# Two feed-forward layers after an attention: the second layer moved into the program of the first

### Which function is being tuned?

```python
def _attn_ref(q, k, v, tau):            # 4 batches, 8 heads, 576 x 64
    scores = scale * np.matmul(q, k.transpose(0, 1, 3, 2))
    thresh = np.max(scores, axis=-1, keepdims=True) - tau
    scores = np.where(scores >= thresh, scores, -1000000000.0)
    attn = softmax(scores)              # written out in the original
    return np.matmul(attn, v)

def _moe_ref(x, w_in, w_out):           # x 2304 x 512, w_in 512 x 2048
    r = np.maximum(x @ w_in, 0.0)
    return (r * r) @ w_out

def _moe2_ref(x, w_in, w_out):          # same sizes, its own weights
    h = x @ w_in
    sp = np.where(h > 20.0, h, np.log1p(np.exp(np.minimum(h, 20.0))))
    return (h * np.tanh(sp)) @ w_out
```

### Which lines change?

The second layer's steps become slots of the same program, behind those of the first layer, without a barrier. The attention's buffers are given back in the allocator, and the second layer's take their place. The hidden tiles of the second layer use the four banks of the scores and transposes; its accumulators take three of four banks in turn, moving on by three with each block. x1 has two split sets, the second of which lies on the first layer's. The raw weights of the second layer are staged in `y2`, the later output tile, in place of `probs`. Exponential, logarithm and Newton results are written in place. The split of the next block's x1 is spread over four slots within a block, and a block's output is stored in three transfers in place of one. The diff is cut to its core; `second_layer` is removed whole.

```diff
--- before.py
+++ after.py
 BEGIN = [41, 59, 77, 95, 113, 131, 148, 164, 180]
 BESIDE = 6
 STEP_AT = {BEGIN[b] + f + (f // 8 if b < BESIDE else 0): (b, f) for b in range(NB1) for f in range(FT)}
-SLOTS = BEGIN[-1] + FT + LAG2 + 1
...
 NB = TOK // TB
+TT = TB // P
 LEAD = 3
 HRING = 4
 GRING = 4
+BEGIN2 = BEGIN[-1] + FT
+SLOTS = BEGIN2 + NB * FT + LEAD + 1
...
+def second_step_at(s):
+
+    return s - BEGIN2 if 0 <= s - BEGIN2 < NB * FT else None
+
...
+        tau1 = sb("tau1", [P, 1])
+
+        attention = ExitStack()
+
+        def early(name, shape, dt=F32):
+            return attention.enter_context(nc.sbuf_tensor(name, shape, dt))
...
+        q_raw = early("q_raw", [P, SEQ])
+        k_raw = early("k_raw", [P, SEQ])
...
+        probs = early("probs", [P, PRING, SEQ])
...
+        attention.close()
+        x1_raw = sb("x1_raw", [P, DT, TB])
+        x1_hi0 = sb("x1_hi", [P, DT, TB], F32R)
+        x1_lo0 = sb("x1_lo", [P, DT, TB], F32R)
+        g2_hi = sb("g2_hi", [P, GRING, TB], F32R)
+        g2_lo = sb("g2_lo", [P, GRING, TB], F32R)
+        g2 = sb("g2", [P, 2, TB])
+        capped = sb("capped", [P, 2, TB])
+        num = sb("num", [P, 2, TB])
+        h_num = sb("h_num", [P, 2, TB])
+        inv = sb("inv", [P, 2, TB])
+        ratio = sb("ratio", [P, 2, TB])
+        y2 = sb("y2", [P, 4, DM])
+        two = sb("two", [P, 1])
+
+        def second_half(x):
+            return x[:, :, :, :].rearrange("p u t n -> p (u t n)")[:, 0:DT * TB].rearrange("p (t n) -> p t n", t=DT)
+
+
+        x1_hi = [x1_hi0[:, :, :], second_half(x_hi)]
+        x1_lo = [x1_lo0[:, :, :], second_half(x_lo)]
...
         def w2_raw(f):
-            return probs[:, :, :].rearrange("p t k -> p (t k)")[:, f % 2 * 2 * DM:(f % 2 + 1) * 2 * DM]
+            return y2[:, f % 2 * 2:f % 2 * 2 + 2, :].rearrange("p t n -> p (t n)")
...
+        hidden2 = [scores[:, 0, 0:TB], scores[:, 1, 0:TB], pT[:, 0:TB], pT[:, 512:512 + TB]]
+
+        banks = [outs, hidden, acc[0], acc[1]]
+
+        def acc2(b, t):
+            return banks[(TT * b + t) % 4]
...
-        READ_AT[BEGIN[-1] + FT + 1] = NB1 - 1
+        READ_AT[BEGIN[-1] + FT + 2] = NB1 - 1
+
+        SPLIT2_AT = {BEGIN2 + FT * (b - 1) + 5 + t: (b, t) for b in range(NB) for t in range(DT)}
+        READ2_AT = {BEGIN2 + FT * (b + 1) + LEAD: b for b in range(NB)}
...
             def load_second_weights(f):
                 if f == 0:
-                    sp.wait_ge(pT_ready, TILES)
+                    for parity in range(2):
+                        sp.wait_ge(stored[parity], stored_up_to(4 * PAIRS, parity))
                 if f >= 2:
                     sp.wait_ge(w2_split, f - 1)
...
+            def load_x1(b):
+
+                sp.wait_ge(y_stored, 16 * -(-(b + 1) * TB // TB1))
+                if b > 0:
+                    sp.wait_ge(x1_split, DT * b)
+                sp.dma_start(x1_raw[:, :, :],
+                             x1.rearrange("(t p) n -> p t n", p=P)[:, :, b * TB:(b + 1) * TB]
+                             ).then_inc(x1_loaded, 16)
+
+            def store_out(b):
+                for t in range(TT):
+                    if t == 1:
+                        sp.wait_ge(acc2_read_dve, b + 1)
+                    else:
+                        sp.wait_ge(acc2_read_act, 2 * b + (1 if t == 0 else 2))
+                    rows = slice(b * TB + t * P, b * TB + (t + 1) * P)
+                    sp.dma_start(out[rows, :], y2[:, t, :]).then_inc(out_stored, 16)
...
+                if s == BEGIN[-1] + 2:
+                    load_x1(0)
                 if s in SECOND_AT and SECOND_AT[s] + 2 < FT:
                     load_second_weights(SECOND_AT[s] + 2)
+                if s in READ2_AT:
+                    store_out(READ2_AT[s])
+                k = second_step_at(s)
+                if k is not None and k % FT == 3 and k // FT + 1 < NB:
+                    load_x1(k // FT + 1)
             sp.wait_ge(y_stored, 16 * NB1)
+            sp.wait_ge(out_stored, 16 * TT * NB)
...
+            def low_second(k):
+                pool.wait_ge(g2_high, k + 1)
+                pool.tensor_tensor(g2_lo[:, k % GRING, :], g2[:, k % 2, :], g2_hi[:, k % GRING, :].bitcast(F32),
+                                   ALU.subtract).then_inc(g2_split, 1)
...
+                if s == BEGIN[-1]:
+
+                    pool.wait_ge(out_summed, 4 * PAIRS)
+                    pool.memset(two[:, :], 2.0).then_inc(two_ready, 1)
+                k = second_step_at(s - 1)
+                if k is not None:
+                    low_second(k)
...
+            def high_x1(b, t):
+                act.wait_ge(x1_loaded, 16 * (b + 1))
+                if b == 1:
+                    act.wait_ge(hidden_ready, STEPS)
+                if b >= 2:
+                    act.wait_ge(hidden2_ready, FT * (b - 1))
+                copy(x1_hi[b % 2][:, t, :], x1_raw[:, t, :]).then_inc(x1_high, 1)
+
+            def exponential_of(k):
+                act.wait_ge(capped_ready, k + 1)
+                act.activation(capped[:, k % 2, :], capped[:, k % 2, :], ACT.Exp).then_inc(e_ready, 1)
+
+            def high_second(k):
+                act.wait_ge(g2_ready, k + 1)
+                if k >= GRING:
+                    act.wait_ge(g2_used, k + 1 - GRING)
+                copy(g2_hi[:, k % GRING, :], g2[:, k % 2, :]).then_inc(g2_high, 1)
+
+            def invert_denominator(k):
+                if k == 0:
+                    act.wait_ge(two_ready, 1)
+                act.wait_ge(num_ready, k + 1)
+                act.activation(inv[:, k % 2, :], num[:, k % 2, :], ACT.Ln, bias=two[:, 0:1]).then_inc(log_ready, 1)
+                act.wait_ge(log_ready, k + 1)
+                act.activation(inv[:, k % 2, :], inv[:, k % 2, :], ACT.Exp, scale=-1.0).then_inc(inv_den_ready, 1)
+
+            def read_acc2(b):
+                if b > 0:
+                    act.wait_ge(out_stored, 16 * TT * b)
+                act.wait_ge(acc2_done, 2 * b + 1)
+                copy(y2[:, 0, :], acc2(b, 0)[:, :]).then_inc(acc2_read_act, 1)
+                act.wait_ge(g2_used, FT * (b + 1))
+                copy(y2[:, 2, :], acc2(b, 2)[:, :]).then_inc(acc2_read_act, 1)
...
                     high_second_weights(SECOND_AT[s])
+                if s in READ2_AT:
+                    read_acc2(READ2_AT[s])
+                k = second_step_at(s)
+                if k is not None:
+                    exponential_of(k)
+                if second_step_at(s - 1) is not None:
+                    high_second(second_step_at(s - 1))
+                if k is not None:
+                    invert_denominator(k)
+                if s in SPLIT2_AT:
+                    high_x1(*SPLIT2_AT[s])
 
...
+            def low_x1(b, t):
+                dve.wait_ge(x1_high, DT * b + t + 1)
+                dve.tensor_tensor(x1_lo[b % 2][:, t, :], x1_raw[:, t, :], x1_hi[b % 2][:, t, :].bitcast(F32),
+                                  ALU.subtract).then_inc(x1_split, 1)
+
+            def cap(k):
+                dve.wait_ge(hidden2_ready, k + 1)
+                dve.tensor_scalar(capped[:, k % 2, :], hidden2[k % HRING], 20.0, None, ALU.min
+                                  ).then_inc(capped_ready, 1)
+
+            def numerator(k):
+                dve.wait_ge(e_ready, k + 1)
+                e = capped[:, k % 2, :]
+                dve.scalar_tensor_tensor(out=num[:, k % 2, :], in0=e, scalar=2.0, in1=e, op0=ALU.add, op1=ALU.mult
+                                         ).then_inc(num_ready, 1)
+                dve.wait_ge(num_ready, k + 1)
+                dve.tensor_tensor(h_num[:, k % 2, :], hidden2[k % HRING], num[:, k % 2, :], ALU.mult
+                                  ).then_inc(h_num_ready, 1)
+
+            def finish(k):
+
+                r = k % 2
+                dve.wait_ge(inv_den_ready, k + 1)
+                dve.scalar_tensor_tensor(out=ratio[:, r, :], in0=num[:, r, :], scalar=2.0, in1=inv[:, r, :],
+                                         op0=ALU.add, op1=ALU.mult).then_inc(ratio_ready, 1)
+                dve.wait_ge(ratio_ready, k + 1)
+                dve.scalar_tensor_tensor(out=ratio[:, r, :], in0=ratio[:, r, :], scalar=2.0, in1=inv[:, r, :],
+                                         op0=ALU.subtract, op1=ALU.mult).then_inc(newton_ready, 1)
+                dve.wait_ge(newton_ready, k + 1)
+                if k >= 2:
+                    dve.wait_ge(g2_split, k - 1)
+                dve.scalar_tensor_tensor(out=g2[:, r, :], in0=ratio[:, r, :], scalar=-1.0, in1=h_num[:, r, :],
+                                         op0=ALU.mult, op1=ALU.mult).then_inc(g2_ready, 1)
+
+            def read_acc2(b):
+                if b > 0:
+                    dve.wait_ge(out_stored, 16 * TT * b)
+                dve.wait_ge(acc2_done, 2 * b + 2)
+                dve.tensor_copy(y2[:, 1, :], acc2(b, 1)[:, :]).then_inc(acc2_read_dve, 1)
...
                     low_second_weights(SECOND_AT[s])
+                if s in READ2_AT:
```

(231 more changed lines are left out.)

24 lines of the change are left out of this document (removed).

### What did one profiled run look like?

The page is one execution under the profiler, slowest core; times in us unless marked ns, Lnnn a source line. Parts: engine busy times, 40 slices in busy tenths (PEclk is TensorE's granted clock), DMA queues, the critical chain, the costliest instruction groups (busy, mean ns, idle before and its releaser), DMA issues. The chain is left out here.

```text
span 1229.6 us, 21330 instructions
## 1 busy us (share of the span) xinstructions
PE 1123.3 (91%) x7472; PEld 1049.8 (85%) x7472; DVE 803.6 (65%) x2014; ACT 645.3 (52%) x1205; POOL 593.1 (48%) x642
## 2 busy tenths in 40 slices
PE   4777769999999999999999999769999999999997
PEld 3655669999999999999999999669898888989896
DVE  5777777676767766767640102457787878777785
ACT  3555556655656565656553334545454555555453
POOL 4555467867686767776754444412221222222121
PEclk9888889999999999999999999979999999999999
DMA  4332342212231212211111203510100001010000
GB/s 120 106 98 85 85 126 55 57 48 57 57 86 33 73 38 69 72 52 54 28 28 35 70 1 94 181 52 1 52 0 19 32 0 51 0 51 0 26 0 26
DMA packets 72899, 65.04 MB, mean 53 GB/s; under 512 B 25456, under 2 KB 58224, under 8 KB 72816
## 3 DMA queue, kind: packets, MB, share of 16 engines
q1 hardware_dynamic: 68064, 59.27, 16.9%
q10 hardware_dynamic: 4752, 4.72, 1.1%
HBM read 49.81 MB, written 14.16 MB: 52 GB/s over the span
## 5 line engine op out<-in xcount | busy, mean ns | idle before, releaser
L106 PE MATMUL hidden<-x_hi,w_hi 128*128 128x256 f32 (+1 forms) x960 | 292.8, 305 | 22.6 <-DVE x_lo L886 18.0
L107 PE MATMUL hidden<-x_lo,w_hi 128*128 128x256 f32 (+1 forms) x960 | 292.3, 304 | 0.0
L108 PE MATMUL hidden<-x_hi,w_lo 128*128 128x256 f32 (+1 forms) x960 | 291.7, 304 | 0.0
L835 POOL TENSOR_TENSOR g_lo<-g,g_hi 128x384 fp32r<-128x384 f32 x96 | 97.9, 1020 | 323.5 <-ACT g_hi L844 323.5
L106 PEld LDWEIGHTS hidden<-x_hi,w_hi 128*128 128x128 f32 x960 | 181.5, 189 | 27.0 <-DVE x_lo L886 18.2
L541 DVE TENSOR_SCALAR_CACHE_REDUCE s_neg<-scores 128x576 f32<-128x576 f32 x144 | 108.2, 751 | 127.2 <-PE scores L655 127.1
L107 PEld LDWEIGHTS hidden<-x_lo,w_hi 128*128 128x128 f32 x960 | 181.3, 189 | 3.3
L463 ACT ACTIVATE probs<-s_neg,neg_top 128x576 f32<-128x576 f32 x144 | 111.9, 777 | 133.5 <-DVE s_neg L541 133.5
L108 PEld LDWEIGHTS hidden<-x_hi,w_lo 128*128 128x128 f32 x960 | 181.6, 189 | 0.0
L387 POOL TENSOR_SCALAR probs<-probs,inv_sum,flat 128x576 f32<-128x576 f32 x144 | 126.5, 879 | 81.2 <-DVE inv_sum L563 80.8
L106 PE MATMUL acc<-g_hi,w_hi 128*128 128x256 f32 x576 | 162.2, 282 | 0.2 <-POOL g_lo L405 0.2
(11 more groups left out here) (75 smaller groups left out, 2440.7 us busy)
## 6 DMA issues: line engine op xcount, KB each, us to landing
k_raw<-kT SPq DMA_DIRECT2D x64, 144.0 KB, 2.8
q_raw<-qT SPq DMA_DIRECT2D x64, 144.0 KB, 2.9
x_raw<-x SPq DMA_DIRECT2D x9, 512.0 KB, 4.6
x<-y ACTq DMA_DIRECT2D x9, 512.0 KB, 3.0
x_raw<-x SPq DMA_DIRECT2D x6, 768.0 KB, 5.4
out<-y SPq DMA_DIRECT2D x6, 768.0 KB, 3.9
v_raw<-v SPq DMA_DIRECT2D x32, 128.0 KB, 2.4
probs<-w_in SPq DMA_DIRECT2D x16, 256.0 KB, 2.8
```

The source lines that it names most:

```text
L106: pe.matmul(out, a_hi, b_hi, start=first, stop=False, **flags)
L107: pe.matmul(out, a_hi, b_lo, start=False, stop=False, **flags)
L108: return pe.matmul(out, a_lo, b_hi, start=False, stop=last, **flags)
L835: pool.tensor_tensor(g_lo[:, f % GRING, :], g[:, f % 2, :], g_hi[:, f % GRING, :].bitcast(F32), ALU.subtract).then_inc(g_split, 1)
```

### What were the times without the change?

| what | before |
|---|---|
| time, median of 3 (lowest to highest) | 1229.35 us (1227.58 to 1229.71) |
| the profiled execution's own time | 1231.35 us |
| its span in the profile | 1229.6 us |
| TensorE products busy | 1123.3 us, 91% |
| VectorE busy | 803.6 us, 65% |
| ScalarE busy | 645.3 us, 52% |
| GpSimd busy | 593.1 us, 48% |
| mean granted TensorE clock | 0.973 |

### Did it help?

Faster: a run takes 1.5% less time than it did.

| what | before | after |
|---|---|---|
| time, median (lowest to highest) | 1229.14 us (1227.58 to 1229.71, 4 runs) | 1210.88 us (1209.91 to 1211.32, 4 runs) |
| span of the profiled execution | 1229.6 us | 1209.0 us |
| start of the last TensorE product | 1223.88 us | 1205.26 us |
| mean granted TensorE clock | 0.973 | 0.979 |

The ratio is 0.9852, with a 95% interval of 0.9835 to 0.9869: 18.3 us faster.

What follows compares the result with a forecast made beforehand. TensorE was taken to bound the kernel save at the joints; removing about 32 us would give 1197, and charging back 8 us for the join stall, 2 for reloads and 1 for bank waits gave 1208 us, range 1199 to 1218.

Steps and rivals of the forecast that it cites:

- What was to be taken away: Join and second-layer drains: idle 18 us, half clock 3, five of six drains 7, refills 4; about 32 us gone.
- What the join would still cost: At the join, the last three weight splits and last accumulator reading stand before the first gate chains: 8 us stall.
- The copy of the accumulators: At the join, layer one's accumulators are last read near 807 us, where TensorE is ready at 799; part of 8 us.
- The slower reloads and the bank waits: Weight reloads slower behind the earlier x1 transfer, 2 us; new bank waits at the seams, 1 us.
- Steady steps and attention stay as they are: Outside the joints, second-layer steps (4.19 us each, 96 steps needing 402 us) and attention were to keep their times.

Runs made afterwards that it cites:

- the kernel with the late readings: The changed kernel with each second-layer block's drain put back on TensorE, accumulator readings left three steps into the next block: 1247.84 us, ratio 1.0148.

### Why was the prediction right?

The time forecast, 1208 us in a range of 1199 to 1218, held the measured 1210.88 us. The main cause of the gain is that TensorE no longer stands still between the layers, nor at the end of each block of the second: with the wait at the join put back alone the kernel took 1222.23 us, with the drain of each block put back alone 1219.94 us, against 1210.88 us with neither and 1229.14 us before. These two make 20.5 us. The join of the kernel before cost some 2.6 us more still (21.3 us of idle time and half clock, where the run with the wait put back has 18.7), and products that the change made slower took 5.0 us back, as told below.

- **What was to be taken away: forecast 32 us, right.** The idle 18 us, the half clock of 3.3 us behind it, and five seams of 2.0 us each (1.25 and 0.1 us at the drain, 0.6 us at the refill and slower first products) make 31.3 us in the trace before. All of it is gone: TensorE has no wait at the seams after, and putting the drains back costs 9.1 us.

- **What the join would still cost: forecast 8 us, measured 7.4, the cause right and the size in part luck.** The cause was said to be the program order of VectorE and ScalarE, where the last splits of weights stand in front of the first gate chains, and the runs bear it out: with these splits moved behind, the stall and the half clock after it went. The Trainium skill says the same in "PSUM — Partial Sum Buffer", section "Engine vs sequencer instructions": the queues of ScalarE, VectorE and GpSimd are strict FIFO. By that rule the trace agrees: VectorE took up a tile at 797.1 us that had been ready since about 792.9. But the 8 us were forecast as one wait, from 799 to 807 us. TensorE was ready at 802.0 and went on at 806.7, a wait of 4.7 us; the other 2.7 us are eight products at half clock (1.6 us lost) and two later waits (1.04 us), which the forecast had not counted. The end came near 807 us because layer one had ended 3.1 us late: in the run with 100 bytes in front of the buffers layer one ends 2.2 us earlier, and TensorE waits from 799.9 to 804.8.

- **The copy of the accumulators: named beside the gate chain, and it does not hold TensorE alone.** The forecast has the first second-layer accumulation need both the gate chain and the reading of layer one's accumulators, and puts the stall's end at the reading. The profile names this copy as the releaser of 4.5 us. With the copy one slot earlier the kernel took 1211.79 us, and TensorE waited 5.0 us for `g_lo` instead. In the changed kernel both arrived within a microsecond of each other, at 806.0 and 806.5 us, and taking away one left the other.

- **The slower reloads and the bank waits: 3 us charged, not found in this form.** No wait of TensorE in layer one's last block was added, and the seams show nothing: successive `capped` operations stand 4.20 to 4.22 us apart across them and 4.21 us within a block. With the banks fixed instead of rolling, five seams lost 0.6 us each.

- **"Steady steps and attention stay as they are": the step that failed.** The 256-column products of layer one went from about 118.3 ns to between 118.7 and 120.0. From TensorE's 400th to its 5400th product the kernel before takes 656.3 us and the changed one 661.1. Of these 4.8 us, 1.5 are the stretch at half clock at 650 us and 3.3 the slower pace. The last product of layer one, with the second layer's products in front of it (4.2 us) taken off, starts at 793.5 us where it was 790.3: 3.1 us later, though this execution had begun 1.2 us earlier. The second layer's undisturbed step (the mean distance of successive `capped` operations in the last block) went from 4.187 to 4.207 us, 1.9 us over 96 steps; it lies in the nine 512-column products, which went from 230.7 to 232.9 ns.

  The change moved the layer buffers in front of the attention's. With this order alone, in the kernel before, the time rose by 4.6 us (ratio 1.0034, 1.0022 to 1.0047), with a pace of 119 to 120 ns; with 100 bytes put in front of the buffers in the changed kernel, layer one's pace was 118.6 to 118.7 ns and the time 1208.56 us. So placement is shown as the cause of layer one's slower pace. It is not shown as the cause of the half clock at 650 us: the run with the copy one slot earlier has the buffers of the changed kernel and the same wait of 1.82 us, and its clock stayed full; it took 659.8 us for the 5000 products. The second layer's step stayed at 4.203 us with the 100 bytes and at 4.207 us with fixed banks, and its cause is open.

The sum by the traces: 31.3 gained, less 7.4 at the join, 3.1 in layer one and 1.9 in the second layer's steps, gives 18.9, where the last product starts 18.6 earlier. The forecast gain was 21 us, from 32 less 8, 2 and 1. It came within 3 us because the 3 us that it charged wrongly stood in for 5.0 us that it did not see, which is luck.

With the splits moved, only 2.0 of the 7.4 us came back in the trace (3.1 us between the medians), which no step of the prediction foresaw. A gate step takes VectorE about 3.45 us without other work, against TensorE's 4.2. A weight split adds 1.6 us of waiting and 1.23 of work, and a split of x1 1.07 and 0.55, so the steps with an x1 split take 4.8 us. The lead of three steps covers the four of these in a block, but not on top of a backlog; that last is read from the run with the splits moved and was not tried by itself.

### What carries over to other kernels?

Joining two stages removes the wait between them only as far as the engines that feed TensorE can take up the new stage's first work: list, in program order, what stands in front of it, with the idle time of each item and not its busy time alone. When a wait names its releaser, look for what arrives next; moving the named one may only change the name. And when buffers are reordered, compare the pace of products, and the granted clock, in a stretch that the change should not touch.

### What was not expected of the hardware?

- The start address of operands in SBUF changes TensorE's pace. With the layer buffers at the new addresses, 256-column products start every 120.0 ns from 690 to 735 us; shifted by 100 bytes, every 118.6 to 118.7 ns. The Trainium skill, "SBUF — State Buffer", section "Operand start alignment", gives the multiple of the element size as a matter of legality, and says that its runs timed nothing; the time measured here is thus beyond it. Which operand matters was not tried.
- How long TensorE stood still did not alone decide whether its granted clock fell. At the drains, 1.1 us each, it stayed at 1.00. After a wait of 1.8 us at about 648 us it stayed at 1.00 in three of the ten traces (the kernel before, the accumulators read one slot earlier, the 100 bytes) and fell to half for a while in the seven others, the changed kernel among them, where products then started 0.21 us apart instead of 0.12. The wait is 1.82 to 1.84 us in all ten; what decided is open. After 4.5 us of idle time at the join it was at half: eight products at 0.44 us a piece on average, where 0.23 is usual. After 3.0 us, in the kernel with the late readings, it also fell, and the windows of that seam show 0.65 and 0.67.
